# GpSimd takes a share of the operand splits, and copies and loads are placed anew, in an attention and two-FFN kernel

**Profiler page.** The page is one execution under the profiler, slowest core; times in us unless marked ns, Lnnn a source line. Parts: engine busy times, 40 slices in busy tenths (PEclk is TensorE's granted clock), DMA queues, the critical chain, the costliest instruction groups (busy, mean ns, idle before and its releaser), DMA issues.

```text
span 1572.7 us, 25693 instructions
## 1 busy us (share of the span) xinstructions
PE 1550.3 (99%) x9054; PEld 1529.3 (97%) x9054; DVE 1170.6 (74%) x1899; ACT 886.0 (56%) x1734; POOL 258.4 (16%) x372
## 2 busy tenths in 40 slices
PE   8999999999999999999999999999999999999999
PEld 6999999999999999999998999999999999999999
DVE  7676876667888987877868777667667986876874
ACT  6887777777776643443434653444455643443442
POOL 7765574720210000000000000010100000000000
PEclk9999999999999999999999999999999999999999
DMA  8486767848657645245253643553548646245231
GB/s 291 129 269 207 236 219 244 278 165 303 231 197 248 215 161 160 87 156 175 78 190 114 235 159 136 201 178 139 193 167 288 200 149 195 76 141 186 84 123 41
DMA packets 183040, 284.82 MB, mean 181 GB/s; under 512 B 17536, under 2 KB 158848, under 8 KB 182912
## 3 DMA queue, kind: packets, MB, share of 16 engines
q1 hardware_dynamic: 182912, 283.19, 54.0%
HBM read 168.82 MB, written 114.29 MB: 180 GB/s over the span
## 4 chain that ended last, share of the span: by engine, by line
PE 88%; DVE 5%; ACT 4%; issue 1%; DMA 1%; SPq 1%; POOL 0%; ACTq 0%; DVEq 0%; POOLq 0%
PE bank L1007 41%; PE bank L1030 26%; PE bank L875 15%; PE bank L829 2%; DVE gf L1528 1%; PE bank L842 1%; DVE b L1521 1%; PE bank L867 1%; PE bank L866 1%; PE bank L865 1%; PE bank L864 1%; DMA g_dram<-g_st 0%; DVE w_lo L1589 0%; ACT prob L1092 0%; ACT w_hi L1213 0%
## 5 line engine op out<-in xcount | busy, mean ns | idle before, releaser
L1007 PE MATMUL bank<-gf,f_hi 128*128 128x384 f32 x2688 | 682.7, 334 | 5.6 <-DVE u_b L1537 2.4
L1007 PEld LDWEIGHTS bank<-gf,f_hi 128*128 128x128 f32 x2688 | 484.8, 188 | 8.5 <-DVE u_b L1537 3.5
L1030 PE MATMUL bank<-xf,w_hi 128*128 128x384 f32 x1792 | 457.2, 336 | 6.1 <-DVE u L1679 3.5
L1007 PE MATMUL bank<-gf,f_lo 128*128 128x384 f32 x1344 | 449.0, 334 | 0.0
L1171 ACT ACTIVATE gf<-b 128x768 fp32r<-128x768 f32 x336 | 278.1, 845 | 257.6 <-PE bank L1007 161.6
L1528 DVE TENSOR_TENSOR gf<-b,gf 128x768 fp32r<-128x768 f32 x336 | 314.4, 952 | 50.3 <-ACT gf L1171 50.3
L1030 PEld LDWEIGHTS bank<-xf,w_hi 128*128 128x128 f32 x1792 | 325.0, 189 | 8.0 <-DVE u L1679 4.4
L1030 PE MATMUL bank<-xf,w_lo 128*128 128x384 f32 x896 | 300.5, 335 | 0.0
L1007 PEld LDWEIGHTS bank<-gf,f_lo 128*128 128x128 f32 x1344 | 252.3, 188 | 0.0
L1521 DVE TENSOR_TENSOR b<-b,b 128x768 f32<-128x768 f32 x192 | 181.8, 951 | 0.0
L875 PE MATMUL bank<-x_hi,wi_hi 128*128 128x384 f32 x496 | 169.2, 341 | 2.7 <-DVE g_st L1613 2.6
(11 more groups left out here) (121 smaller groups left out, 1721.3 us busy)
## 6 DMA issues: line engine op xcount, KB each, us to landing
b<-g_dram SPq DMA_DIRECT2D x192, 384.0 KB, 4.5
g_dram<-c_st SPq DMA_DIRECT2D x256, 192.0 KB, 1.9
g_dram<-g_st SPq DMA_DIRECT2D x128, 192.0 KB, 2.7
s_dram<-su_s SPq DMA_DIRECT2D x20, 512.0 KB, 4.6
k_raw<-k SPq DMA_DIRECT2D x32, 288.0 KB, 4.5
q_sb<-q SPq DMA_DIRECT2D x48, 192.0 KB, 2.6
y_dram<-o_st SPq DMA_DIRECT2D x48, 192.0 KB, 1.9
x_raw<-y_dram SPq DMA_DIRECT2D x24, 384.0 KB, 5.1
```

Source lines behind the costliest of these rows:

```text
L1007: last = mm(dst[:, 0:H], w[:, 2 * i + kt, cols], x[:, half, kt, :], start=q_ < 3 and i == 0 and kt == 0 and h == 0, stop=q_ >= 4 and i == ...
L1030: last = mm(dst[:, 0:H], w[:, form, cols], x[:, half, kt, :], start=i < 3 and kt == 0 and h == 0, stop=i >= 4 and kt == 1 and h == 2, skip ...
```

**Old kernel.**

| | before |
|---|---|
| time, median of 3 runs | 1574.76 us (1574.43 to 1575.61) |
| profiled execution, its own time | 1574.48 us |
| its span in the trace | 1572.7 us |
| mean granted clock of TensorE | 0.998 |
| TensorE matmul busy | 1550.3 us, 99% |
| VectorE busy | 1170.6 us, 74% |
| ScalarE busy | 886.0 us, 56% |
| GpSimd busy | 258.4 us, 16% |

**Task.**

```python
k_p = k.reshape(B, H, Sp, pool, D).mean(axis=3)      # B 8, H 8, S 576, D 64, pool 8
v_p = v.reshape(B, H, Sp, pool, D).mean(axis=3)
scores = scale * np.matmul(q, k_p.transpose(0, 1, 3, 2))
scores = scores - np.max(scores, axis=-1, keepdims=True)
attn = np.exp(scores)
attn = attn / (np.sum(attn, axis=-1, keepdims=True) + 1e-09)
out = np.matmul(attn, v_p)
...
h = x @ w_in                                         # layer 0: 512 -> 2048
g = np.where(h >= 1, h, np.where(h <= -1, 0.0, (h + 1) ** 2 / 4))
x = g @ w_out                                        # 2048 -> 512
...
r = np.maximum(x @ w_in2, 0.0)                       # layer 1
out = (r * r) @ w_out2
```

**Patch.** GpSimd makes the low halves of weight tiles 4 to 7 of layer 0 (`tile_low`), alternating with the late sums of u = 20 to 23, and those of forms 0 to 2 (`form_low`), where VectorE made both. VectorE makes U2 ahead of the clips of the pair before; the activation of the C12 block uses U3's buffer in place of U2's and runs at the start of the next pair. Loads, high copies and low halves of the weight tiles, and the token sums, are placed at other slots or units, in layer 0 and on the way to layer 1. Form 4 and form 5 change places in SBUF. Core of the diff:

```diff
@@ -53,6 +53,7 @@
     ALL = SUPERS * UNITS
     EARLY_SUMS, SUMS = 2 * JP + 4, 4 * JP
     X_AT, X_AFTER = (0, 1, 2, 3, 0, 2, 3, 1), {4: 0, 5: 2, 6: 3, 7: 1}
+    POOL_TILES, POOL_FORMS = 4, 3
     SUMS_FROM, SUMS_EACH = 14, 5
...
 
-        his = 154, 64, 112, 12, 40, 80, 96
+        his = 154, 64, 112, 12, 80, 40, 96
         f_hi = forms("f_hi", his, F32R)
...
 
+        def on_pool(layer, p):
+
+            return layer == 0 and p >= POOL_TILES
+
+        def formed_by_pool(layer, f):
+
+            return layer == 0 and f < POOL_FORMS
+
         def c22_count(n):
 
...
                     load_sum(u)
-                if g == SLOTS - 14:
-                    load_w(0, 0)
+                for p, at_slot in ((0, 68), (1, 98), (4, 114), (2, 117), (3, 120), (6, 124)):
+                    if g == at_slot:
+                        load_w(0, p)
+                if g == 111:
                     load_x(0, BEGIN[0])
-                if g == SLOTS - 12:
-                    load_w(0, 1)
-                if g == SLOTS - 9:
-                    load_w(0, 2)
-                if g == SLOTS - 7:
-                    load_w(0, 3)
-                if g == SLOTS - 6:
-                    load_w(0, 4)
-                if g == SLOTS - 3:
-                    load_w(0, 6)
 
             def store_out(o):
                 s, n = divmod(o, 8)
...
                     if p == 1:
-                        sp.wait_ge(h_full, SLOTS - NF)
+                        sp.wait_ge(h_full, 5 * NF)
                     if p in (2, 3, 6, 7):
...
@@ -801,7 +802,25 @@
                 weights_low(j)
             for g in range(SLOTS):
                 slot(g)
-            for u in range(EARLY_SUMS, SUMS):
+            def tile_low(p):
+                for part, cols in enumerate((slice(0, 3), slice(3, 7))):
+                    pool.wait_ge(w_hi_ready, 2 * p + part + 1)
+                    pool.tensor_tensor(w_lo[p][:, cols, :], w_raw[p][:, cols, :], w_hi[p][:, cols, :].bitcast(F32),
+                                       ALU.subtract).then_inc(split_by_gpsimd, 1)
+
+            def form_low(f, i):
+                rows = slice(2 * i, 2 * i + 2)
+                pool.wait_ge(f_hi_ready, 4 * f + i + 1)
+                pool.tensor_tensor(f_lo[f][:, rows, :], f_raw[f][:, rows, :], f_hi[f][:, rows, :].bitcast(F32),
+                                   ALU.subtract).then_inc(split_by_gpsimd, 1)
+
+            for n in range(3 * JP - EARLY_SUMS):
+                tile_low(POOL_TILES + n)
+                late_sums(EARLY_SUMS + n)
+            for f in range(POOL_FORMS):
+                for i in range(4):
+                    form_low(f, i)
+            for u in range(3 * JP, SUMS):
                 late_sums(u)
 
         @block.tensor
...
@@ -987,7 +1006,10 @@
                     pe.wait_ge(p1_taken, 2 * s + m + 1)
 
             def form_ready(layer, f, i):
-                pe.wait_ge(f_ready, 28 * layer + 4 * f + i + 1)
+                if formed_by_pool(layer, f):
+                    pe.wait_ge(split_by_gpsimd, NF - WI_DVE + 2 * (JP - POOL_TILES) + 4 * f + i + 1)
+                else:
+                    pe.wait_ge(f_ready, 4 * (f + (7 * layer - POOL_FORMS)) + i + 1)
 
             def block_unit(n, m):
 
@@ -1036,8 +1058,10 @@
 
                 made = n - N0[layer]
                 if i == 0:
-                    if made < JP:
-                        pe.wait_ge(w_ready, 2 * (layer * JP + made) + 2)
+                    if on_pool(layer, made) and made < JP:
+                        pe.wait_ge(split_by_gpsimd, NF - WI_DVE + 2 * (made - POOL_TILES) + 2)
+                    elif made < JP:
+                        pe.wait_ge(w_ready, 2 * (layer * POOL_TILES + made) + 2)
                     if made < 2 and layer == 0:
                         pe.wait_ge(g_made, SLOTS - 2)
                     elif made == 0:
...
 
-            def w_high(layer, p):
+            def w_high(layer, p, part):
+                cols = (slice(0, 3), slice(3, 7))[part]
                 act.wait_ge(w_in_[p], 32 * (layer + 1))
-                for cols in (slice(0, 3), slice(3, 7)):
-                    copy(w_hi[p][:, cols, :], w_raw[p][:, cols, :], ACT.Copy).then_inc(w_hi_ready, 1)
+                copy(w_hi[p][:, cols, :], w_raw[p][:, cols, :], ACT.Copy).then_inc(w_hi_ready, 1)
 
             def slot(g):
                 for a in pairs_at(g, "high"):
...
@@ -1234,12 +1258,13 @@
                 for a in pairs_at(g, "exp"):
                     if a < BY_TWOS:
                         exps(a)
-                for i, at_slot in enumerate((11, 10, 8, 8, 7, 6, 6)):
-                    if g == SLOTS - at_slot:
+                for i, at_slot in enumerate((115, 116, 119, 120, 121, 122, 123)):
+                    if g == at_slot:
                         tokens2_high(0, BEGIN[0], i)
-                for p, at_slot in ((0, 9), (1, 5), (2, 3), (3, 1)):
-                    if g == SLOTS - at_slot:
-                        w_high(0, p)
+                for p, part, at_slot in ((0, 0, 72), (0, 1, 74), (1, 0, 102), (1, 1, 104), (2, 0, 124), (2, 1, 125),
+                                         (3, 0, 126), (3, 1, 127)):
+                    if g == at_slot:
+                        w_high(0, p, part)
 
             act.wait_ge(mask_made, 1)
             copy(warm[:, :], half_sb[:, :], ACT.Exp)
...
                 act.wait_ge(c22_made, quad(0, n) + 1)
+                if quad(0, n) >= 2:
+                    act.wait_ge(c12_ready, quad(0, n) - 1)
...
             def z12(n):
-                z = u2[n % 2]
+                z = u3[n % 2]
+                act.wait_ge(c22_clipped, quad(0, n) + 1)
...
@@ -1358,8 +1386,10 @@
                 s, p = divmod(n, JP)
                 at_ = f"{p}{place}"
                 if s == BEGIN[layer]:
-                    for one in {"0B": (4,), "0C": (5,), "2A": (6,), "2B": (7,)}.get(at_, ()):
-                        w_high(layer, one)
+                    for one in ({"0A": (4,), "0C": (5,), "2A": (6,), "2B": (7,)},
+                                {"0B": (4,), "0C": (5,), "2A": (6,), "2B": (7,)})[layer].get(at_, ()):
+                        w_high(layer, one, 0)
+                        w_high(layer, one, 1)
                     order = {"2C": (0,), "6A": (1, 2, 3), "6B": (4,), "6C": (5, 6)}
                 else:
                     order = {"2A": (0,), "2B": (1, 2), "4A": (3,), "6A": (4,), "6B": (5, 6)}
@@ -1376,6 +1406,9 @@
 
                 for m in (n, n + 1):
                     first_product(layer, m)
+                if layer == 0 and n > N0[0]:
+                    z12(n - 2)
+                    z12(n - 1)
                 aside(layer, n, "A")
                 for m in (n, n + 1):
                     if layer == 0:
@@ -1392,19 +1425,20 @@
                     else:
                         z21(m)
                 aside(layer, n, "C")
-                if layer == 0:
-                    for m in (n, n + 1):
-                        z12(m)
+                if layer == 0 and n == JPS - 2:
+                    z12(n)
+                    z12(n + 1)
 
             def to_next_layer(n):
 
-                for at_unit, forms_ in ((150, (0,)), (165, (1,)), (166, (2, 3)), (168, (4,)), (169, (5, 6))):
+                for at_unit, forms_ in ((155, (0,)), (166, (1,)), (167, (2,)), (168, (3,)), (170, (4,)), (171, (5, 6))):
                     if n == at_unit:
                         for i in forms_:
                             tokens2_high(1, 0, i)
-                for p, at_unit in enumerate((156, 161, 164, 168)):
+                for p, at_unit in enumerate((157, 162, 169, 171)):
                     if n == at_unit:
...
@@ -1617,13 +1651,13 @@
                 for m, at_slot in ((6, 3), (7, 6)):
                     if g == at_slot:
                         keys(m)
-                tokens(0, BEGIN[0], {SLOTS - 11: ((0, 1),), SLOTS - 10: ((0, 2), (1, 0)), SLOTS - 9: ((1, 1), (0, 3)),
-                                     SLOTS - 8: ((0, 4), (1, 2)), SLOTS - 7: ((1, 3),), SLOTS - 6: ((1, 4),),
-                                     SLOTS - 5: ((1, 5), (1, 6))}.get(g, ()))
-                for p, at_slot in ((0, 7), (1, 4), (2, 2)):
-                    if g == SLOTS - at_slot:
-                        w_low(0, p, 0)
-                        w_low(0, p, 1)
+                tokens(0, BEGIN[0], {115: ((0, 1),), 116: ((0, 2), (1, 0)), 117: ((1, 1),), 118: ((0, 3), (0, 4)),
+                                     120: ((1, 2),), 121: ((1, 3),), 122: ((1, 4),), 123: ((1, 5),),
+                                     124: ((1, 6),)}.get(g, ()))
+                for p, part, at_slot in ((0, 0, 74), (0, 1, 79), (1, 0, 104), (1, 1, 109), (2, 0, 125), (2, 1, 126),
+                                         (3, 0, 127), (3, 1, 127)):
+                    if g == at_slot:
+                        w_low(0, p, part)
 
             for one in rest:
                 last = vec.memset(one[:, :, :], 0.0)
@@ -1675,7 +1709,7 @@
```

(42 more changed lines are left out.)

**Forecast.** TensorE was taken as the bound, busy 1550.3 of 1572.7 us; -3.5 - 1 - 1 - 3.3 + 5.7 + 3.3 summed to about +0.2 us, no change: 1575.5 us predicted, range 1569.5 to 1581.5.

**Effect.** Change in run time: +0.56%.

The changed kernel takes 1583.6 us (median; 1582.44 to 1585.87) where the kernel before, beside it, takes 1574.6 us: a ratio of 1.0056, 95% interval 1.0044 to 1.0069, so it is 9.0 us slower. The profiled execution took 1583.8 us, its span is 1581.6 us.

A forecast was written before the change was run, and what follows sets the result against it.

The forecast's parts named there:

- The stop: TensorE wants tile 7 near 430 us, has it near 438.5, stands some 8 us: net +5.7 us.
- The early gaps: Earlier work in the last slots was to win back about 1 us of TensorE's time.
- the slots: The last slots, where work done earlier was to save about 1 us.
- the later waits, -3.5 us: First products of layer 0: most of TensorE's later waits for U2 and the clip of C11 go, -3.5 us.
- The old clock dip, -3.3 us: Granted clock of 0.66 in the 10 us from 464 us was to go, -3.3 us.
- The turn to the second product, -1 us: Where layer 0 turns from first to second product, another 1 us was to be saved.
- its dip: Clock dip that TensorE's long wait for tile 7 would probably bring, +3.3 us.

**Why the prediction was wrong: the stop was foreseen, the gains around it were not there.**

The main cause of the 9.0 us is one place in GpSimd's program: the low half of weight tile 7 is made behind the sums of u = 22, whose data arrives only at 430.4 us. TensorE wants the tile at 429.0 us and gets it at 438.5 us, and its clock is at half for 5 us of work behind the stop. With the tile put ahead of those sums and nothing else changed, the changed kernel takes 1575.9 us, 0.05% above the kernel before and no longer 0.56%. With GpSimd's tiles in the change's order put alone into the kernel before, that kernel takes 1583.35 us, 8.7 us more than its own.

Step by step:

- *The stop.* The prediction had tile 7 ready near 438.5 us, wanted near 430, and a stop of some 8 us with a clock dip behind it; the trace shows 438.5, 429.0 and 9.4 us, and a granted clock of 0.54 in the window from 434 us. That it fits so well is part luck. The load of the sums was expected 2.5 us earlier than before and came 0.8 us earlier; GpSimd was expected to need 5.2 to 7.9 us for the tile and needed 4.1. By the Trainium skill, page "TensorE: Matmul & The Clock Gate", section "What's actually happening", the array's clock is passed at 1.2 or 2.4 GHz by how busy it has been; the trace agrees: the granted clock is 1.00 in the full window from 414 us, falls to half near 433 us, inside the stop, and stays there for 5 us of work behind it.
- *The early gaps.* About 1 us was to come from the slots, and 1.9 us came; which of the moved loads and copies brought it was not tried. The gaps of 1.0 and 1.2 us for U2, up to 424 us, went as well; with tile 7 first and the clips of C12 ahead of U2 again, one of 3.0 us came back there. Both gains lie ahead of the stop and were swallowed by it: TensorE only reached tile 7 sooner. The prediction counted the stop as 5.7 us, from 432.8 us, where it had the kernel before use the tile, to 438.5 us; so the 1 us of the slots could not be counted beside it.
- *The step that failed: the later waits, -3.5 us.* Most of these waits of TensorE were to go, as VectorE has less to do. They grew: from 440 to 515 us TensorE waited 3.9 us for U2 and the clip of C11 before and 7.3 us after. The reading was that VectorE itself comes late. But ScalarE is what it waits for, and the trace of the kernel before shows it already. There TensorE's longest wait for the clip of C11 is the end of this chain:

```profile
457.50 1.34 ACT L1152 ACTIVATE f_hi<-f_raw 128x512 fp32r<-128x512 f32 x2 [4.78 <-DMA f_raw<-moe_w_out]
...
461.66 0.56 DVE L1730 SCALAR_TENSOR_TENSOR c_st<-u,c_st 128x384 f32<-128x384 f32 x1 [2.09 <-ACT u L1340]
...
463.29 0.61 PE L1030 MATMUL bank<-xf,w_hi 128*128 128x384 f32 x2 [1.54 <-DVE c_st L1724]
```

  ScalarE's waits of the changed kernel from 464 to 500 us:

```profile
ACT f_hi L1176 <- DMA f_raw<-moe_w_out: 6.2, 1, 6.2
ACT gf L1195 <- DMA b<-g_dram: 4.6, 1, 4.6
```

  The copy of form 0 stands in ScalarE's program ahead of the activation of C22 and C11 of its pair, and the copy of b, the activated tokens loaded back for the second product, ahead of those of the next; while a copy waits for the load, they wait too, then VectorE's clip, then TensorE:

```profile
466.18 2.71 ACT L1176 ACTIVATE f_hi<-f_raw 128x512 fp32r<-128x512 f32 x4 [6.22 <-DMA f_raw<-moe_w_out]
...
469.98 1.09 DVE L1766 SCALAR_TENSOR_TENSOR c_st<-u,c_st 128x384 f32<-128x384 f32 x1 [5.96 <-ACT u L1367]
...
472.05 0.62 PE L1052 MATMUL bank<-xf,w_hi 128*128 128x384 f32 x2 [3.05 <-DVE c_st L1760]
```

  VectorE stands idle for 5.96 us in the middle of it: it had time to spare. In the kernel with tile 7 first, which shows the same two waits of ScalarE (6.0 and 4.6 us), putting those copies behind C22 and C11 took the time from 1575.9 to 1571.9 us, and putting them behind C21 as well took it to 1568.3 us. In the changed kernel itself the part of the copies is read from its trace alone. Why the waits were shorter in the kernel before was not tried. By the Trainium skill, page "PSUM — Partial Sum Buffer", section "Engine vs sequencer instructions", the queues of ScalarE, VectorE and GpSimd are strict FIFO; the trace agrees: the activation of C22 starts at 468.79 us, when the copies are done, and tile 7 at 434.33 us, when the sums are. Both delays are one thing, an instruction that could run behind one whose data is missing.
- *The old clock dip, -3.3 us.* It did not go but became two: 0.83 and 0.85 in the windows from 474 and from 484 us, about 3.2 us together, each behind one of those gaps. It rested on the same waits as the point above.
- *The turn to the second product, -1 us.* It did not come. In the 36.8 us from the first matmul of the second product on, TensorE stood for 2.1 us before and 2.9 us after.
- *What the share on GpSimd is worth.* The four tiles bring nothing by themselves: with them alone moved to GpSimd and tile 7 first, the kernel before became 2.3 us slower (ratio 1.0013, 1.0004 to 1.0023). VectorE's work in the stretch fell, but its clips that ran beside GpSimd's subtractions took up to 2.7 us instead of 0.55. The share of the three forms was not tried alone.

Added up from the traces, as an estimate: when TensorE gets tile 7, at 438.5 us, it is about 5.4 us behind the kernel before (which started at 386.1 us and reaches this place at 433.1 us, behind 44.8 us of work and 2.2 us of waits); the half clock behind the stop adds some 2.5 us, the longer waits until 515 us add 3.4 us, and the low clock there costs about the same in both. That is some 11 us, and 10.8 us is what the second product begins late. Of this, 1.9 us come back later: between 600 and 900 us TensorE waited 3.4 us for VectorE's sums before and 0.7 us after.

So the prediction's sum had +5.7 and +3.3 us for the stop and its dip, about right beside 5.4 and 2.5 us, and -8.8 us of gains. Of these 7.8 us did not come, and the 1 us of the slots, which did, went into the stop. Its +0.2 us on 1574.8 us make 1575.0 us, where it said 1575.5, and its range ended at 1581.5 us. That the order of U2 and C12 as such brings or costs something was not shown: with tile 7 first it made 1575.9 us one way and 1576.4 us the other.

**What to carry to other kernels.**

When work moves to another engine, look at its place in that engine's program and not only at the engine's idle time: whatever stands ahead of it, a late load above all, is now on its path. A wait that names an engine is followed one releaser further before it is called a lack of time; here VectorE was named, stood idle itself, and ScalarE behind it stood at a copy for a DMA. Copies whose load may be late, and whose own result has time, belong behind everything of the same stretch that others wait for.

**What the hardware showed.**

VectorE and GpSimd held each other up here, VectorE harder: GpSimd's two subtractions for a tile took 4.09 us with VectorE idle (tile 7) and 4.51 us beside its clips (tile 6), while a clip went from 0.55 to 2.74 us. VectorE, then GpSimd, in the changed kernel:

```profile
420.05 2.74 DVE L1778 SCALAR_TENSOR_TENSOR c_st<-u,c_st 128x384 f32<-128x384 f32 x1
422.70 0.54 DVE L1729 TENSOR_TENSOR u<-bank,p 128x384 f32<-128x384 f32 x1
...
419.66 2.71 POOL L808 TENSOR_TENSOR w_lo<-w_raw,w_hi 128x1024 fp32r<-128x1024 f32 x1
```

The clip of C12 reads two SBUF operands and otherwise takes 0.55 us (its median is 552 ns); begun while GpSimd subtracts, it ends 0.42 us after GpSimd does. VectorE's additions for C21, which take one of two operands from PSUM, keep their length: all 64 took 544 to 559 ns, one of them, at 471.0 us, beside GpSimd's subtractions for form 0. By the Trainium skill, page "SBUF — State Buffer", section "SBUF: two separate sides", VectorE with two SBUF inputs and a GpSimd operation that reads SBUF share a port pair under an exclusive lock: whichever starts first has it for the whole instruction, and "the other fully blocks". The trace agrees: GpSimd began at 419.66 us and the clip at 420.05 us. There may be a loop in it, too: this clip ends at 422.8 us, SyncE's queue has the store of C12 behind it, then the store of the sums before at 423.17 us, and the load of the sums of u = 22 only then, at 426.02 us. So GpSimd's tile 6 can have delayed the very data that its tile 7 stood behind. This is read from the order alone: the kernel before, without tile 6 on GpSimd, issued that load at 426.80 us, and how much of the stop the slowed clips made was not tried.
